# Loads of k and q a block earlier, weight splits moved forward, and a new order at the seam between attention and the first MLP

### What does this kernel compute?

```python
# attention: keep = is_sink | in_window
scores = scale * q @ k.T;  scores = where(keep, scores, -1e9)
a = exp(scores - max(scores));  x = a / (sum(a) + 1e-9) @ v       # -> 1536 x 512
# first MLP, w_in 512 x 2048, w_out 2048 x 512
h = x @ w_in
P = a[0] + a[1]*h + a[2]*h**2 + a[3]*h**3
Q = 1 + |b[0]|*|h| + |b[1]|*h**2
y = (P / (Q + 1e-6)) @ w_out
# second MLP, same sizes
h = max(y @ w_in_2, 0);  out = (h*h) @ w_out_2
```

### What does the change do?

- The load of k and q of block i+1 now stands where that of block i stood, ahead of the values of block i-1; block 2's is issued before the loop.
- The weight tiles loaded and split within the attention loop follow a new pace: 0, 3, 5, 7, 10, 12, 14, 17, 19, 21 tiles by loop steps i = 2 to 11 (before: 1, 3, 4, 6, 7, 9, 10, 12, 13, 15). Tile 21 then waits until two tiles of g are split.
- ScalarE's head of group 1 comes ahead of a copy of turned P.
- VectorE finishes group 0 ahead of the cast and split of x block 10; it finishes group 1 between the two halves of the last normalise.
- The cast of the last x block moves from ScalarE to VectorE.

```diff
+        W_FIRST = FT + FREE
+
+        def w_pace(i):
+
+            return min(W_FIRST, (7 * (i - 2) + 2) // 3)
+
...
             sp.dma_start(coef[:, 4:6], coef_b.partition_broadcast(128)).then_inc(coef_in, 16)
+            load_qk(2)
             n = 0
             for i in range(2, NB):
-                load_qk(i)
+                if i + 1 < NB:
+                    load_qk(i + 1)
                 load_v(i - 1)
-                while n < min(FT + FREE, 3 * (i - 1) // 2):
+                while n < w_pace(i):
                     load_weights(*W_ORDER[n])
                     n += 1
...
             def split_weights(m, f):
                 n = w_tile(m, f)
+                if n == W_FIRST:
+                    pool.wait_ge(glo_done, 2)
...
                 set_ones(i - 1)
-                while w < min(FT + FREE, 3 * (i - 1) // 2):
+                while w < w_pace(i):
                     split_weights(*W_ORDER[w])
                     w += 1
...
-            def x_cast(x):
-                act.wait_ge(xt_done, x + 1)
-                nc.scalar.activation(x_hi[:, :, x * BLK:(x + 1) * BLK],
-                                     ps[:, t_place("x", x)[0], :].rearrange("p (c n) -> p c n", c=KT),
-                                     ACT.Copy).then_inc(xa_hi, 1)
-
...
                 if s == PAIRS_ALL + 2:
                     invert(0)
+                    head(1)
                 if 0 <= s - 4 < PAIRS_ALL:
                     copy_turned(s - 4)
...
-                if s == PAIRS_ALL + 2:
-                    head(1)
...
                 invert(n)
-                if n == 2:
-                    x_cast(NB - 1)
...
                 if s == PAIRS_ALL + 2:
                     make_p(0)
+                    finish_g(0)
                 if s in X_SLOTS[:-1]:
                     x_cast(X_SLOTS.index(s))
                     x_split(X_SLOTS.index(s))
...
-                if s == PAIRS_ALL + 2:
-                    finish_g(0)
...
                 split_g(n - 1)
                 if n == 2:
+                    x_cast(NB - 1)
                     x_split(NB - 1)
...
                 make_p(n)
                 if n == 1:
                     normalise(2 * NB - 2)
+                finish_g(n)
+                if n == 1:
                     normalise(2 * NB - 1)
-                finish_g(n)
```

### What did one profiled run look like?

One profiled execution on the slowest core, in us unless ns is written; L12 is line 12 of the kernel. 1 busy time (PEld: TensorE's weight loads), 2 busy tenths in 40 slices (PEclk: granted clock), 3 DMA queues, 4 the chain that ended last, 5 costly groups with the idle time before them and its releaser, 6 DMA issues.

```text
span 619.7 us, 10629 instructions
## 1 busy us (share of the span) xinstructions
PE 603.5 (97%) x4231; PEld 500.3 (81%) x4231; DVE 395.4 (64%) x740; ACT 307.3 (50%) x534; POOL 138.3 (22%) x159
## 2 busy tenths in 40 slices
PE   7999996999999999999999999999999999999997
PEld 6878785888888888888888888888888888888886
DVE  3788778999999999879999764444332222322222
ACT  5677765767778776767776432221222221222221
POOL 2353485221000000000003578883100000000000
PEclk9899998999999999999999999999999999999999
DMA  7577651211000000000001133330010000100001
GB/s 220 165 248 243 208 157 52 68 35 52 17 1 1 1 0 2 0 2 0 1 0 35 49 92 98 102 93 10 1 68 1 0 1 1 50 20 0 1 0 68
DMA packets 18689, 33.50 MB, mean 54 GB/s; under 512 B 2552, under 2 KB 3064, under 8 KB 18640
## 3 DMA queue, kind: packets, MB, share of 16 engines
q1 hardware_dynamic: 18640, 32.83, 17.8%
HBM read 29.67 MB, written 3.15 MB: 53 GB/s over the span
## 4 chain that ended last, share of the span: by engine, by line
PE 96%; DVE 2%; issue 1%; ACT 0%; ACTq 0%
PE ps L486 42%; PE ps L526 21%; PE ps L504 21%; PE ps L444 4%; PE ps L384 3%; PE ps L416 3%; PE ps L453 1%; PE ps L391 1%; PE ps L537 0%; DVE qs L771 0%; DVE qs L750 0%; PE ps L364 0%; DVE pv L775 0%; DVE x_lo L781 0%; DVE qs L768 0%
## 5 line engine op out<-in xcount | busy, mean ns | idle before, releaser
L486 PE MATMUL ps<-x_hi,wi_hi 128*128 128x512 f32 x384 | 150.7, 393 | 0.0
L486 PE MATMUL ps<-x_hi,wi_lo 128*128 128x512 f32 x384 | 150.3, 391 | 0.0
L486 PE MATMUL ps<-x_lo,wi_hi 128*128 128x512 f32 x384 | 149.9, 390 | 0.0
L843 DVE TENSOR_TENSOR g_lo<-pv,g_hi 128x512 fp32r<-128x512 f32 x48 | 36.3, 756 | 171.7 <-ACT g_hi L685 171.7
L504 PE MATMUL ps<-g_hi,wo 128*128 128x512 f32 x384 | 127.5, 393 | 2.7 <-DVE x_lo L781 2.7
L685 ACT ACTIVATE g_hi<-pv 128x512 fp32r<-128x512 f32 x48 | 30.4, 632 | 198.3 <-PE ps L526 190.4
L526 PE MATMUL ps<-wo,g_hi 128*128 128x512 f32 x384 | 126.0, 390 | 0.0
L504 PEld LDWEIGHTS ps<-g_hi,wo 128*128 128x128 f32 x384 | 72.3, 188 | 18.3 <-DVE x_lo L781 3.1
L486 PEld LDWEIGHTS ps<-x_lo,wi_hi 128*128 128x128 f32 x384 | 72.8, 189 | 15.4
L486 PEld LDWEIGHTS ps<-x_hi,wi_lo 128*128 128x128 f32 x384 | 72.4, 188 | 15.3
L486 PEld LDWEIGHTS ps<-x_hi,wi_hi 128*128 128x128 f32 x384 | 72.4, 188 | 15.2
(11 more groups left out here) (63 smaller groups left out, 791.1 us busy)
## 6 DMA issues: line engine op xcount, KB each, us to landing
raw<-in_w_in_dram SPq DMA_DIRECT2D x32, 256.0 KB, 3.1
raw<-in_w_out_dram SPq DMA_DIRECT2D x32, 256.0 KB, 2.7
v_sb<-in_v_t_dram SPq DMA_DIRECT2D x12, 264.0 KB
out_dram<-raw SPq DMA_DIRECT2D x12, 256.0 KB, 2.3
k_sb<-in_k_f_dram SPq DMA_DIRECT2D x11, 272.0 KB, 4.3
vp_sb<-in_v_t_dram SPq DMA_DIRECT2D x22, 132.0 KB
q_sb<-in_q_f_dram SPq DMA_DIRECT2D x11, 256.0 KB, 4.8
vp_sb<-in_v_t_dram SPq DMA_DIRECT2D x22, 8.2 KB
```

Source lines behind the costliest of these rows:

```text
L486: last = nc.tensor.matmul(ps[:, bank, :], wt[:, f, w], xt[:, d, t], start=(k == 0), stop=(k == 3 * KT - 1))
L843: nc.vector.tensor_tensor(g_lo[:, n % 2, :], pv[:, n % 2, :], fl(g_hi[:, n % 2, :]), ALU.subtract).then_inc(glo2_done, 1)
```

### How fast was the old version?

| what | value |
|---|---|
| time, median of 3 runs | 621.92 us (619.81 to 622.98) |
| the profiled execution | 621.5 us, its span 619.7 us |
| TensorE matmul (PE) busy | 603.5 us, 97% |
| VectorE (DVE) busy | 395.4 us, 64% |
| ScalarE (ACT) busy | 307.3 us, 50% |
| GpSimd (POOL) busy | 138.3 us, 22% |
| 48 to 64 us: PE, DVE, POOL busy; DMA rate | 15.38, 13.90, 7.75 us; 247 GB/s |
| 96 to 104 us: PE, DVE, POOL busy | 3.48, 6.51, 0.69 us |
| granted TensorE clock, 16 to 32 us | 0.83 |
| granted TensorE clock, 104 to 112 us | 0.83 |
| granted TensorE clock, 112 to 304 us | 1.00 |

### What was predicted before the run?

The prediction took TensorE, busy 97% of the span, to bound the kernel, with only its idle time before about 104 us to win. It summed 2.5 + 2.7 + 0.8 = 6 us to 616.0 us, range 612.5 to 620.5.

### Did it help?

The edit saved 1.1% of the run time.

The kernel after takes 614.89 us (median, 613.45 to 615.86) against 622.38 us before in the same comparison: ratio 0.9886, 95% interval 0.9858 to 0.9913, so faster by about 1.1%, 7.5 us between the two medians, and the interval lies wholly under 1. The profiled execution took 614.87 us, its span 613.1 us, 6.6 us less than that of before.

What follows compares the result with a forecast made beforehand.

Steps and rivals of the forecast that it cites:

- 2.5 us won in the attention stage: Attention stage: with k and q loaded ahead of the values, 2.5 us of an estimated 4 us extra is won.
- 2.7 us at the seam: First down projection: cast and split of the last x come about 2.8 us earlier, so TensorE's 2.7 us idle goes.
- 0.8 us of granted clock: Granted clock: about 0.8 us may come back, 0.83 of it behind the seam.
- POOL's weight splits slow VectorE's operations on two SBUF operands: Seam: with POOL's splits done earlier, VectorE speeds up; the all-SBUF step L771 took 1.68 us beside POOL, 0.70 without.
- The step that fell: Seam, before the last turn of x: the last normalise ends about when it did, so TensorE's 2.3 us idle mostly stays.
- The other step: Whole kernel: TensorE, busy 97%, is the bound; only its idle time before about 104 us can be won.
- four blocks as waiting for k and q: Attention stage: block 10's step has 1.4 us extra, blocks 6, 7 and 11 smaller extras, an estimated 4 us in all.
- the long wait "before block 2": Attention stage, ahead of block 2: the long wait stays, since that block's load keeps its place in the queue.
- The way to slower that was named: Ten attention blocks: late values or POOL's ones stop TensorE about 1 us each, giving 628 us; chance of slower 0.08.

### Why the prediction came out right, and where it was not

The forecast was 616.0 us (612.5 to 620.5), a sum of 2.5 us won in the attention stage, 2.7 us at the seam and 0.8 us of granted clock. The kernel takes 614.89 us. The cause of the 7.5 us is twofold and was measured part by part: about 4.5 us come from a shorter VectorE chain at the seam between attention and MLP, about 3.0 us from the attention stage, where k and q no longer queue behind weight tiles. That the sum came out near is in part luck. The seam gave more than the 2.7 us forecast for it and the clock behind it nothing, and the attention stage's 3.0 us come only in part from the waits that the forecast counted, of which 1.6 us were there to be won.

**The seam: the mechanism was right, one step fell and the ruler was another.** The forecast saw that POOL's weight splits slow VectorE's operations on two SBUF operands. That held: from the first to the fourth activation group (start to start of the operation that makes Q, L750 before and L751 after) VectorE needs 25.74 us before and 21.27 after; with the old pace put back, so that six tiles are split there again, 24.62 us and 618.34 us in all. Operations with one operand from PSUM do not slow down: L758 took 0.68 us beside POOL and without. The Trainium skill says the same in "SBUF — State Buffer", section "Who interferes with whom": a VectorE instruction with two SBUF inputs contends with a POOL instruction that reads SBUF, one with at most one SBUF input (outside the 2-port modes) does not. The trace agrees. It is also nearer to a full block than to a sharing, as a stretch of the two engines after the change shows, first VectorE, then POOL (timelines, start us, us):

```profile
125.17 1.79 DVE L751 SCALAR_TENSOR_TENSOR qs<-qs,cf,qa 128x512 f32<-128x512 f32 x1
```

```profile
125.00 1.41 POOL L357 TENSOR_TENSOR wo<-raw,wo 128x512 fp32r<-128x512 f32 x1 [4.39 <-ACT wo L650]
```

POOL holds until 126.41 us; L751, which takes 0.75 us alone, starts 0.17 us behind POOL and ends at 126.96, 0.55 us behind POOL's end. At half speed beside POOL it would have ended at about 126.5, an estimate from these three times.

The step that fell: "the last normalise still ends about when it did, so the 2.3 us mostly stays". TensorE's wait there fell to 0.7 us. Counted from the operation that makes the first group's Q, VectorE ends the last normalise after 13.3 us (80.69 to 94.00), where it was 15.0 (82.79 to 97.80); that first Q itself fell from 1.68 to 0.75 us, which the forecast had not counted.

The other step: TensorE's idle time was counted as the thing to be won. It is not the ruler. From the fourth of VectorE's operations that make Q (one an activation group) to the end every one of nine traces needs 511.1 to 511.2 us, whatever TensorE did before. Until POOL has split its last tiles VectorE needs 5.81 us a group (L751 starts at 125.17, 130.97 and 136.78 us) where TensorE needs 5.46 us (2.73 and 2.73). A TensorE that comes out of the seam sooner waits for VectorE later. In the chain of the kernel after (start us, us, what) the group steps that are 2.73 us elsewhere become 2.98 to 3.02:

```profile
122.21 2.78 PE ps L514 x12
124.99 2.72 PE ps L496 x12
127.71 2.98 PE ps L514 x12
130.69 2.72 PE ps L496 x12
133.41 0.10 issue
133.51 3.01 PE ps L514 x12
...
150.93 2.97 PE ps L514 x12
153.90 2.73 PE ps L496 x12
```

TensorE starts its sixth up projection 8.2 us earlier than before (103.10 against 111.28 us), and 1.6 us of that are given back by 154 us; what VectorE gained, 6.6 us, remains.

So the term of 0.8 us for the granted clock behind the seam was worth nothing. Two kernels that share the order of VectorE and the pace show it. In one (the new pace alone, 623.31 us) the clock stayed at full level behind the seam, in the other (earlier loads and new pace, 617.86 us) it fell to the lower of its two levels, 1.2 GHz, for 3.4 us. Their rows, each stretch from the same place of the seam (columns: stretch; us; busy PE, PEld, DVE, ACT, POOL; granted clock; DMA share; GB/s), first the one with the full clock:

```profile
104.50:110.50 6.00, 4.63 (x20) 3.83 (x21) 5.27 (x6) 2.96 (x6) 4.32 (x4) 1.00 0.13 44
```

```profile
98.10:104.10 6.00, 4.60 (x13) 3.65 (x14) 5.24 (x6) 2.98 (x6) 4.29 (x4) 0.72 0.17 46
```

The seam took 23.23 us with the clock at 1.00 and 23.24 with it at 0.72. Term by term, by VectorE's measure: the pace alone is worth 2.5 us, the order of VectorE and ScalarE 1.1 us under the old pace, both 4.5 us, since each makes the other more useful.

**The attention stage: the size was about right, the reason half right.** The forecast put 2.5 us on k and q; about 3.0 us came in the median, 2.1 in the profiled pair. With only the loads of k and q put back where they were the kernel took 620.35 us, and with only them moved forward 618.57 us, so this part is worth 5.5 us beside the new pace and about 4 without it. Waits for k and q are seen in every trace with whole tiles and the old order (1.6 to 3.8 us) and in none with the new one. But the forecast read four blocks as waiting for k and q, an estimate of 4 us; the times at which the loads landed in the kernel before show two, 0.4 us ahead of block 6 and 1.1 us ahead of block 10.

It also said that the long wait "before block 2" would stay, as its load keeps its place. It fell from 2.92 to 0.53 us, which is not shown to be the change's doing (it took 2.36 us with the new loads and pace and the old order), and it was never a wait for that load: k and q had landed at 11.9 us, the block's first scores were already done, and the stall came in the middle of a pair. The chain of the kernel before (start us, us, what):

```profile
12.06 0.38 PE ps L384 x8
12.44 0.12 PE ps L391 x8
12.55 0.20 PE ps L384 x5
12.76 2.92 issue
15.67 0.38 PE ps L384
```

It is a place in TensorE's instruction stream. Such stalls come in every trace ahead of matmul 220 or a multiple of 125 matmuls behind it, though not at each of these. With 40 idle matmuls put ahead of the work they stayed at these numbers, 40 matmuls earlier in the work. The page of the profile counts its pieces as a DMA queue of their own (kernel before):

```profile
q8 instruction: 33, 0.54, 0.4%
```

33 pieces of 16 KB: TensorE's 4231 matmuls and 4231 weight loads are 256 to a piece. The stalls follow these pieces: in all nine traces each ends 1.2 to 1.9 us after the last packet of one (here 14.1 and 15.67 us), while the waits for k and q end 0.3 to 5.7 us after one. The Trainium skill has this in "Runtime: NRT & Kernel Launch", section "Instruction fetch mechanics": the stream is refilled in blocks of 16 KiB or 256 instructions through a DMA queue, and crossing a block is "mostly hidden". The trace agrees on the blocks. In the MLPs no such stall is seen, but in the loaded attention stage they take up to 2.9 us each, 2.4 to 8.6 us over the stage in the nine traces.

**The way to slower that was named did not come; another did, where the earlier loads were missing.** Values or POOL's ones that come late, at ten blocks, would have given 628 us. No trace shows TensorE waiting for them. But the new pace alone, without the earlier loads, lengthened the attention stage by about 3.5 us in the median and ate up the seam's gain: 623.31 us. In its profiled execution the stage is 5.2 us longer than before. Waits for k and q are 1.6 us in both, the stalls at pieces of the stream are 6.7 us against 4.5, and the remaining 3 us go with the clock, which stood at its lower level for 13.7 us of the stage against 6.8; no run varied the clock alone. With the 21 tiles loaded to a quarter of their width, in the old order, the kernel took 613.63 us against 620.35: what delays k, q and the stream is the bytes ahead of them, not the order of the queue's waits.

**Left open.** How far the earlier loads shorten the stalls at pieces of the stream is not settled: the profiled executions have 4.5, 6.7 and 8.6 us with the old order and 3.4 to 4.9 us with the new one, but these are single executions and scatter by a microsecond or more. So how the 3.0 us of the attention stage divide between k and q, these stalls and the clock is open too. The trace shows when a piece's packets run (12.5 to 14.1 us for the stall above), not when it was asked for. The order of VectorE and ScalarE without the other two parts was not run.

### What carries over to other kernels?

Find the engine that holds the end by looking for a place from which the rest has the same length in two or three runs: here TensorE was 97% busy, but the time followed VectorE's fourth activation group to 0.1 us, and at the seam TensorE's visible waits and clock did not count one for one. Work moved out of one stage has a price in the stage that takes it: POOL's splits moved forward gained 2.5 us at the seam and lost at least as much through their loads, until k and q were put ahead of them in the queue. An idle time put down to "issue" that stays at the same numbers of instructions, here 125 matmuls apart, when work is put ahead of it belongs to the instruction stream. In the old order such stalls summed to 8.6 us with whole weight tiles and to 2.4 us with light ones, in one execution each.

### What did the runs show of the hardware that was not expected?

- TensorE's stalls without a visible cause stood 125 matmuls of this kernel apart, or a multiple of that, and each ended 1.2 to 1.9 us after a 16 KB piece of the instruction queue had landed. They came while weight tiles, k, q and values loaded at 150 to 290 GB/s, and took up to 2.9 us.
- During the stall of 2.92 us (12.8 to 15.7 us) in the kernel before, the clock fell to its lower level, for 6.8 us (14.5 to 21.4 us). With that stall at 0.53 us it stayed at full level until a stall of 1.53 us at 43 us, with 3.4 us at the lower level behind it (44.9 to 48.3 us).
- The lower level cost nothing at the seam, where VectorE held the chain (23.24 us with 3.4 us of it, 23.23 without). In the attention stage it went with a longer time: 75.6 us without it, stalls and waits taken off, 79.7 us with 13.7 us of it.
- Idle matmuls of 32 columns took 0.21 us each at the start (8.55 us for 40), little less than those of 256 columns ahead of them (2.50 us for 10). Their weight loads, 128 by 128 each, took 8.65 us for the 40 beside them.
